# Turning two of six weight blocks from high and low parts, with the transform's work and loads in another order

### What does this kernel compute?

```python
def reference(x, moe_*, moe2_*):
    X = np.fft.fft(np.fft.fft(x, axis=1), axis=2).real     # x: 2 x 3008 x 256, float32
    x = X.reshape(6016, 256)
    gate = 1 / (1 + np.exp(-(x @ w_gate)))                 # 256 x 1536
    x = (gate * (x @ w_val)) @ w_out                       # 1536 x 256
    h = x @ w_in                                           # 256 x 2048
    return (h * np.cos(h)) @ w2_out                        # 2048 x 256
```

### Which lines change?

Four blocks of weights are turned in a row in plain fp32. Blocks 4 and 5, and the table, are split into high and low parts (`split_hi_w` on ScalarE, `split_lo_w` on VectorE), and turned in three fp32r products for each half and side (`turn_split`). Block 3's result has banks 4 and 5. The raw blocks 4 and 5 are fetched earlier among the input tiles; the sixth input tile waits until the fifth has landed. The loads of `todd` wait for the third input tile and then each for the one before it; those of `tev` wait for the last `todd` and for all blocks to be turned, as block 5's parts lie in the same memory. Odd tiles, even parts, and the work of ScalarE and VectorE that belongs to them, stand in another order. Left out of the diff: the places of buffers in memory and the new semaphores.

```diff
@@ -123,9 +126,9 @@
     gh, gl = put("gh", R + 16352, [4, NC], F32R), put("gl", R + 18360, [4, NC], F32R)
     banks = [top.enter_context(nc.psum_tensor(f"bank{i}", [P, 512], F32)) for i in range(8)]
 
-    TURNED = [banks[i:i + 2] for i in (0, 2, 6, 2, 0, 2)]
-    RESTS = (1, 0, 2, 3, 4, 5)
-    FREED = {3: 1, 4: 0, 5: 3}
+    TURNED = [banks[i:i + 2] for i in (0, 2, 6, 4, 2, 0)]
+    RESTS = (1, 0, 3, 2, 4, 5)
+    FREED = {4: 1, 5: 0}
     lows = lambda i, n: 2 * RESTS.index(i) + n + 1
     turns = draw[:, :].rearrange("p (h n) -> p h n", h=HALVES)
     PX, QX, PH, QH = banks[4:8]
@@ -207,11 +211,12 @@
         load_w(2)
         load_x(1)
         load_w(3)
+        load_w(4)
         load_x(2)
-        load_w(4)
+        load_w(5)
         load_x(3)
-        load_w(5)
         load_x(4)
+        sp.wait_ge(x_in[1], 32)
         load_x(5)
         sp.wait_ge(fold_o, XT - 2)
         load_o1(0)
@@ -372,10 +377,11 @@
         for i, t in enumerate((qh, ql)):
             nc.gpsimd.memset(t[96:P, :].bitcast(F32), 0.0).then_inc(blank, 1)
             pool.wait_ge(blank, 1 + i)
-        for m, (done, count) in enumerate(((x_in[1], 16), (x_in[2], 16), (x_in[0], 32))):
-            pool.wait_ge(done, count)
+        for m, done in enumerate((x_in[2], odd_in[0], odd_in[1])):
+            pool.wait_ge(done, 16)
             pool.dma_start(todd[:, m, :, :, :].rearrange("p c s n -> p (c s n)"), todd_in[m]).then_inc(odd_in[m], 16)
-        pool.wait_ge(x_in[1], 32)
+        pool.wait_ge(odd_in[2], 16)
+        pool.wait_ge(w_done, 2 * WCH)
         for i in range(2 * M):
             pool.dma_start(tev[:, i // M, i % M, :, :].rearrange("p c n -> p (c n)"), tev_in[i]).then_inc(ev_in[i], 16)
 
@@ -550,40 +556,53 @@
         act.dma_start(draw[:, :], dtab).then_inc(d_in, 16)
         act.wait_ge(zeros, 2)
         nc.scalar.activation(scrap[:, 0:4], scrap[:, 4:8], ACT.Sigmoid)
+        act.wait_ge(d_in, 16)
+        nc.scalar.activation(dhl[:, 0, :], draw[:, :], ACT.Copy).then_inc(d_hi, 1)
+        def split_hi_w(i):
+            act.wait_ge(w_in[i % 4], 32)
+            nc.scalar.activation(wh[i], wraw[i % 4][:, :], ACT.Copy).then_inc(w_hi, 1)
+
         turned_hi(0)
         turned_hi(1)
         odd_x_hi(0)
         turned_hi(2)
+        turned_hi(3, (0,))
+        split_hi_w(4)
+        turned_hi(3, (1,))
         turned_lo(1)
+        split_hi_w(5)
+        odd_x_hi(1)
         turned_lo(0)
-        odd_x_hi(1)
-        turned_hi(3, (0,))
+        turned_hi(4, (0,))
+        turned_lo(3)
+        turned_hi(4, (1,))
         turned_lo(2)
-        turned_hi(3, (1,))
-        turned_hi(4)
+        turned_hi(5, (0,))
         odd_x_hi(2)
-        turned_lo(3)
+        turned_hi(5, (1,))
+        turned_lo(4)
+        turned_lo(5)
         odd_x_hi(3)
-        turned_lo(4)
-        turned_hi(5)
+        copy_h(0)
         odd_x_hi(4)
-        copy_h(0)
-        turned_lo(5)
 
         def out1_hi(i):
             act.wait_ge(o1_in[i], 16)
+            if i == 1:
+                act.wait_ge(fold_o, XT)
+                act.wait_ge(mid_d, XT)
+                act.wait_ge(xo_lo, XT)
             nc.scalar.activation(wo[:, i, 0, :, :], stage1(i), ACT.Copy, scale=SCALE1).then_inc(o1_hi, 1)
 
-        act.wait_ge(fold_o, XT)
-        out1_hi(0)
         even_copy(0, 0)
+        odd_hi(0, (0,))
         even_copy(0, 1)
-        odd_x_hi(5)
-        odd_hi(0, (0,))
         even_hi(0, 0)
         odd_hi(0, (1,))
+        even_lo(0, 0)
+        out1_hi(0)
         even_hi(0, 1)
-        even_lo(0, 0)
+        odd_x_hi(5)
         even_lo(0, 1)
         even_copy(1, 0)
         copy_h(1)
@@ -818,21 +837,35 @@
         nc.vector.memset(zero[:, :].bitcast(F32), 0.0).then_inc(zeros, 1)
         dve.wait_ge(zeros, 1)
         nc.vector.memset(scrap[:, :], 0.0).then_inc(zeros, 1)
+        def split_lo_w(i):
+            dve.wait_ge(w_hi, i - 3)
+            nc.vector.tensor_tensor(wl[i], wraw[i % 4][:, :], wh[i].bitcast(F32), ALU.subtract).then_inc(w_lo, 1)
+
+        dve.wait_ge(d_hi, 1)
+        nc.vector.tensor_tensor(dhl[:, 1, :], draw[:, :], dhl[:, 0, :].bitcast(F32), ALU.subtract).then_inc(d_lo, 1)
         fold_rows(0)
         fold_cols(0)
         fold_half(0)
-        for i in range(XT - 1):
+        for i in range(XT - 2):
             fold_rows(i + 1)
+            if i == 1:
+                split_lo_w(4)
             fold_quarter(i)
             fold_cols(i + 1)
+            if i == 1:
+                split_lo_w(5)
             odd_x_lo(i)
-            if i == XT - 2:
-                combine(0)
             fold_half(i + 1)
+        combine(0)
+        odd_x_lo(4)
         mirror(0, 0)
+        fold_rows(5)
+        fold_quarter(4)
+        fold_cols(5)
+        mirror(0, 1)
+        fold_half(5)
+        fold_quarter(5)
         odd_x_lo(5)
-        fold_quarter(5)
-        mirror(0, 1)
         odd_rest(0, range(4))
         def out1_lo(i):
             dve.wait_ge(o1_hi, i + 1)
@@ -1034,15 +1067,27 @@
                 pe.wait_ge(d_in, 16)
                 pe.wait_ge(w0_in, 16)
             else:
-                pe.wait_ge(w_in[i % 4], 16 * (i // 4) + 16)
+                pe.wait_ge(w_in[i], 16)
             for n in range(2):
-                if i in FREED:
-                    pe.wait_ge(wt_lo, lows(FREED[i], n))
                 for h in range(HALVES):
                     if i == 0 and h:
                         pe.wait_ge(w_in[0], 16)
-                    done = nc.tensor.matmul(TURNED[i][n][:, :], turns[:, h, n * P:n * P + P], wraw[i % 4][:, h * WCOL:(h + 1) * WCOL],
+                    done = nc.tensor.matmul(TURNED[i][n][:, :], turns[:, h, n * P:n * P + P], wraw[i][:, h * WCOL:(h + 1) * WCOL],
                                             start=h == 0, stop=h == HALVES - 1)
+                done.then_inc(w_done, 1)
+
+        def turn_split(i):
+            dh, dl = (dhl[:, l, :].rearrange("p (h n) -> p h n", h=HALVES) for l in range(2))
+            pe.wait_ge(d_lo, 1)
+            pe.wait_ge(w_lo, i - 3)
+            for n in range(2):
+                pe.wait_ge(wt_lo, lows(FREED[i], n))
+                cols = slice(n * P, n * P + P)
+                for h in range(HALVES):
+                    part = slice(h * WCOL, (h + 1) * WCOL)
+                    nc.tensor.matmul(TURNED[i][n][:, :], dh[:, h, cols], wh[i][:, part], start=h == 0, stop=False)
+                    nc.tensor.matmul(TURNED[i][n][:, :], dh[:, h, cols], wl[i][:, part], start=False, stop=False)
+                    done = nc.tensor.matmul(TURNED[i][n][:, :], dl[:, h, cols], wh[i][:, part], start=False, stop=h == HALVES - 1)
                 done.then_inc(w_done, 1)
 
         def turn_rest(i):
@@ -1056,6 +1101,8 @@
             b, m = i // M, i % M
             pe.wait_ge(xo_lo, i + 1)
             pe.wait_ge(odd_in[m], 16)
+            if i == 0:
+                pe.wait_ge(wt_lo, lows(3, 1))
             for q in qs:
                 if not b and m == 1:
                     pe.wait_ge(wt_lo, lows(2, 1))
@@ -1081,13 +1128,13 @@
                                 done.then_inc(odd_h, 1)
             return done
 
-        def even_part(b, u):
+        def even_part(b, u, ms=range(M)):
             half, w = P // 2, EH[u]
-            for m in range(M):
+            for m in ms:
                 if m == 0 and b:
                     pe.wait_ge(e_lo, 4 * u + 4)
                 elif m == 0:
-                    pe.wait_ge(wt_lo, lows(4 + u, 1))
+                    pe.wait_ge(wt_lo, lows(5 - u, 1))
                 pe.wait_ge(mid_s, b * M + m + 1)
                 pe.wait_ge(mid_d, b * M + m + 1)
                 pe.wait_ge(ev_in[u * M + m], 16)
@@ -1121,29 +1168,28 @@
         pe.wait_ge(zeros, 1)
         for _ in range(WARM):
             nc.tensor.matmul(banks[7][:, :], zero[:, 0:P], zero[:, :], start=True, stop=True)
-        for i in range(3):
+        for i in range(4):
             turn(i)
-        for i in RESTS[0:3]:
+        for i in RESTS[0:4]:
             turn_rest(i)
-        turn(3)
-        turn(4)
+        turn_split(4)
+        turn_split(5)
         odd_tile(0).then_inc(odd_used, 1)
-        turn_rest(3)
         turn_rest(4)
+        turn_rest(5)
         odd_tile(1).then_inc(odd_used, 1)
-        turn(5)
         odd_tile(2)
-        turn_rest(5)
         even_part(0, 0)
         even_part(0, 1)
         odd_tile(3)
-        odd_tile(4)
         for half in range(2):
             even_rest(0, 0, half)
-        odd_tile(5)
+        odd_tile(4)
+        even_part(1, 0, range(2))
         for half in range(2):
             even_rest(0, 1, half)
-        even_part(1, 0)
+        odd_tile(5)
+        even_part(1, 0, range(2, M))
         even_part(1, 1)
         nyq_rows(0)
         for half in range(2):
```

More of the change, by code:

```diff
@@ L81, in build @@
     R = W0 + 8 * F1
-    xin = [put(f"xin{i}", at, [2, 4, ROW]) for i, at in enumerate((R, R + 2064, R + 10784))]
+    xin = [put(f"xin{i}", at, [2, 4, ROW]) for i, at in enumerate((R, R + 2064, R + 12816))]
```

(6 more changed lines are left out.)

### What did one profiled run look like?

The page is one execution under the profiler, slowest core; times in us unless marked ns, Lnnn a source line. Parts: engine busy times, 40 slices in busy tenths (PEclk is TensorE's granted clock), DMA queues, the critical chain, the costliest instruction groups (busy, mean ns, idle before and its releaser), DMA issues.

```text
span 947.7 us, 14322 instructions
## 1 busy us (share of the span) xinstructions
PE 942.1 (99%) x4136; PEld 767.9 (81%) x4136; DVE 738.5 (78%) x1153; ACT 590.6 (62%) x1082; POOL 649.1 (68%) x526
## 2 busy tenths in 40 slices
PE   9999999999999999999999999999999999999998
PEld 4778888888888888888888888888888888888886
DVE  5979988888888888998766766777676667667666
ACT  4655445445455445555677777677767767777765
POOL 3138778888888799799476666756756665775452
PEclk9999999999999999999999999999999999999999
DMA  9720111211210301213600200110020011001001
GB/s 364 243 90 1 34 45 45 84 43 44 83 66 22 126 33 51 97 43 125 252 1 1 87 1 1 44 44 1 1 87 0 1 44 44 1 1 44 1 1 44
DMA packets 23937, 55.53 MB, mean 59 GB/s; under 512 B 7838, under 2 KB 14762, under 8 KB 23114
## 3 DMA queue, kind: packets, MB, share of 16 engines
q1 hardware_dynamic: 22780, 51.10, 14.9%
q0 software_dynamic: 960, 3.54, 1.0%
q10 hardware_dynamic: 144, 0.26, 0.1%
HBM read 34.66 MB, written 20.24 MB: 58 GB/s over the span
## 4 chain that ended last, share of the span: by engine, by line
PE 98%; DVE 1%; POOL 0%; issue 0%; ACT 0%; DVEq 0%; ACTq 0%; POOLq 0%
PE bank L1215 24%; PE bank L1155 20%; PE bank L1235 9%; PE bank L1237 9%; PE bank L1236 9%; PE bank L1191 7%; PE bank L1192 7%; PE bank L1193 7%; PE bank L1044 2%; PE bank L1072 1%; PE bank L1098 1%; PE bank L1078 0%; PE bank L1123 0%; PE bank L1052 0%; PE bank L1102 0%
## 5 line engine op out<-in xcount | busy, mean ns | idle before, releaser
L446 POOL TENSOR_TENSOR gl<-gv,gh 128x502 fp32r<-128x502 f32 x189 | 241.9, 1291 | 183.1 <-ACT gh L695 183.1
L428 POOL TENSOR_TENSOR al<-act_,ah 128x502 fp32r<-128x502 f32 x144 | 189.7, 1339 | 4.8 <-ACT ah L601 4.7
L956 DVE TENSOR_TENSOR gv<-sn,bank 128x502 f32<-128x502 f32 x192 | 129.7, 676 | 51.2 <-ACT sn L687 48.8
L948 DVE SCALAR_TENSOR_TENSOR rem<-rnd,bank 128x502 f32<-128x502 int32 x192 | 125.5, 674 | 55.8 <-ACT rnd L680 55.4
L695 ACT ACTIVATE gh<-gv 128x502 fp32r<-128x502 f32 x192 | 118.5, 617 | 80.8 <-DVE gv L956 80.6
L423 POOL TENSOR_TENSOR act_<-gate,val 128x502 f32<-128x502 f32 x72 | 112.9, 1568 | 67.1 <-DVE val L892 61.4
L601 ACT ACTIVATE ah<-act_ 128x502 fp32r<-128x502 f32 x144 | 89.5, 625 | 108.1 <-PE bank L1193 47.0
L687 ACT ACTIVATE sn<-rem 128x502 f32<-128x502 f32 x192 | 119.0, 620 | 51.8 <-DVE rem L948 51.8
L1235 PE MATMUL bank<-gh,wo 128*128 128x502 f32 x380 | 148.6, 391 | 0.1
L1237 PE MATMUL bank<-gh,wo 128*128 128x502 f32 x380 | 148.1, 390 | 0.0
L1236 PE MATMUL bank<-gl,wo 128*128 128x502 f32 x380 | 147.9, 389 | 0.0
(11 more groups left out here) (127 smaller groups left out, 1634.7 us busy)
## 6 DMA issues: line engine op xcount, KB each, us to landing
xin<-xq SPq DMA_DIRECT2D x6, 1032.0 KB, 11.5
x_d<-xr SPq DMA_DIRECT2D x6, 1004.0 KB, 3.8
xr<-x_d SPq DMA_DIRECT2D x6, 1004.0 KB, 4.8
out<-yo SPq DMA_DIRECT2D x10, 502.0 KB, 2.8
wo_d<-wot SPq DMA_DIRECT2D x8, 512.0 KB, 2.6
wo<-wo_d SPq DMA_DIRECT2D x8, 512.0 KB, 4.9
w_d<-w2t SPq DMA_DIRECT2D x4, 896.0 KB, 4.7
w2b<-w_d SPq DMA_DIRECT2D x8, 448.0 KB, 6.1
```

The source lines that it names most:

```text
L428: nc.gpsimd.tensor_tensor(al[:, f % 2, s, :], act_[:, s, :], ah[:, f % 2, s, :].bitcast(F32), ALU.subtract).then_inc(a_lo, 1)
L446: nc.gpsimd.tensor_tensor(gl[:, e, :], gv[:, e, :], gh[:, e, :].bitcast(F32), ALU.subtract).then_inc(g_lo, 1)
L956: nc.vector.tensor_tensor(gv[:, e, :], sn[:, e % 2, :], bank_of(q, (C11, C12, C22, CHAIN)[e]), ALU.mult).then_inc(gvs, 1)
```

### How fast was the old version?

| | before |
|---|---|
| median of 3 runs | 949.29 us (949.24 to 949.52) |
| the profiled execution | 949.54 us, span 947.7 us |
| TensorE matmul busy | 942.1 us, 99% |
| VectorE busy | 738.5 us, 78% |
| ScalarE busy | 590.6 us, 62% |
| GpSimd busy | 649.1 us, 68% |
| chain that ended last | TensorE 98%, VectorE 1% |

### What happened to the run time?

| | before | after |
|---|---|---|
| median of 5 runs | 949.29 us (949.06 to 949.52) | 956.75 us (955.89 to 959.82) |
| the profiled execution | 949.54 us, span 947.7 us | 957.07 us, span 955.3 us |
| TensorE matmul busy | 942.1 us | 943.1 us |
| chain that ended last | TensorE 98%, VectorE 1% | TensorE 95%, DMA 3%, issue 1%, VectorE 1% |

A forecast was written before the change was run, and what follows sets the result against it. TensorE was taken to bound the first 57 us. The even part starts 3.6 us later, less some tenths of a ScalarE wait: 3.2 us on 949.3 us gives 952.5 us, range 947.5 to 955.5 us.

The forecast's parts named there:

- The main cause: Before the even part: odd tables fetched one after another, even tables behind the third; 3.6 us later start; slower, chance 0.63.
- The saving on the matmuls: Turns of weight blocks 3, 4 and 5 on TensorE: 10.6 us now, 9.1 us then, 1.5 us less.
- tables that land in time: Other side: tables land in about 5 us each, only the matmul saving and smaller later wait count; 947.6 us.
- the term for the third odd table: Third load of the odd chain: 4 us with the queues nearly to itself, landing at about 36.8 us.
- the first table: First odd table: asked for when the third input tile lands, about 17.8 us; takes 7.5 us, landing at about 25 us.
- The second: Second odd table, fetched after the first: estimated at 7.5 us, landing at about 32.5 us.
- the even table: Even tables wait for the third odd table, need 3 to 6 us more: about 40 us, when the even part starts.
- what follows it: After the even part's start: same work, shorter by some tenths of a wait of ScalarE, making 3.2 us in all.
- The hole in the DMA traffic: Follow-up rival near 25 to 28 us: sixth input tile's wait costs the time; without it 950 to 952 us; no chance given.

### Why the direction of the prediction held, and its size did not

The prediction said 952.5 us, with a range from 947.5 to 955.5 us; 956.75 us was measured.

**The main cause was named rightly.** The change asks for the three odd tables one after another, and for the even tables only when the last odd one has landed. In the changed kernel TensorE finished what it had at 29.96 us, then waited 2.96 us for the second table, 3.28 us for the third and 0.27 us for the first even table, and the even part began at 43.67 us instead of 36.42 us. With the old waits of the odd tables put back, the even tables behind the turned blocks alone, and everything else of the change kept, the kernel took 947.74 us: the chained loads cost 9.0 us of 956.75 us. In the kernel before they cost 8.1 us alone (957.26 against 949.17 us). Most of it is the chain of the odd tables (7.7 us, 955.40 us with it alone), a smaller part the even tables' link (1.9 us, 949.61 us with it alone); the two overlap.

**The saving on the matmuls was sized rightly, but its close agreement with the time is partly luck.** The work was forecast to shrink by 1.5 us, from 10.6 us to 9.1 us for three blocks of weights, as twelve single-pass products of 512 columns take 2.8 us where a plain block takes 3.5 us. In the changed kernel the two blocks turned from high and low parts took 5.56 us (21.24 to 26.80 us), 2.8 us each. With the old waits of the odd tables, the time was 1.4 us below the kernel before (947.74 against 949.17 us), near the 947.6 us forecast for tables that land in time, and the even part began 1.45 us earlier (34.97 against 36.42 us). These 1.45 us are not the forecast's 1.5 us, though. In that profile these two blocks took 6.0 us and TensorE waited 0.70 us before the first of them, so blocks 3, 4 and 5 took 10.1 us with the wait instead of 10.6 us. The first three blocks, whose work is the same, took 1.1 us less (about 10.3 us, from 13.73 us for four, against 11.44 us), and the odd tiles 0.2 us more. In the kernel before, the first products had taken up to 1.06 us each, where later ones take 0.59 us. The profiles with the change have such a slow start too, of 0 to 1.1 us, so nothing shows that the change removes it.

The chain of waits of the kernel before has the first three blocks:

```profile
5.24 11.44 PE bank L1044 x24
```

**The step that failed is the term for the third odd table.** It was set at 4 us, on the argument that it "has the queues nearly to itself". In the changed kernel it took 6.56 us, 2.6 us more and the largest part of the miss of 4.25 us, and in none of the five kernels that load the odd tables one after another did it take under 4.8 us. The DMA traffic while it was on its way shows that it was not alone: the three slices from 33.25 to 38.5 us have 305, 268 and 102 GB/s, 1.18 MB in 5.25 us, and the table is 0.77 MB of that. The sixth input tile had landed by then (asked for at 26.0 us, 4.9 us on its way), but part of the first layer's output weights, asked for at 28.6 us and 5.5 us on its way, ran into it, and the weights' last row followed at 35.6 us, in four-byte pieces. Company alone does not explain the time. In the kernel that keeps the odd chain but not the even tables' link, the third table had the same neighbours and the even tables besides (six of 190 KB), and took 4.89 us. With the row's fetch held back it took 5.47 us; in the kernel before with the chained loads 4.9 us, and without the sixth input tile's wait 6.7 us. Why it takes 6.6 us in one kernel and 4.9 us in another stays open: there is one profile of each. As the Trainium skill has it ("DMA: Bandwidth & Descriptors", Anatomy of one DMA), a load from GpSimd's queue takes about 2.0 us plus its bytes at 436 GB/s; for 770,048 bytes that would be an estimate of 3.8 us. The trace does not reach it: the fastest odd table here took 4.9 us.

**Smaller terms add up to the rest.** The chain started later than forecast: the first table was asked for at 18.94 us, not 17.8. The forecast had read that moment from the kernel before, but the change fetches weight block 4 ahead of the third input tile. With the old order of loads the request behind that tile came at 17.7 and 17.82 us, with the new order at 18.66 to 19.25 us in six kernels. The first table landed at 26.43 us, forecast 25. The second took 6.1 us instead of 7.5 us and landed at about 32.8 us, forecast 32.5, the third at 39.67 us, forecast 36.8 (32.5 + 4 is 36.5), and the even table at 43.54 us. Its forecast, 40 us, was the low end of the stated 3 to 6 us behind the third table; it landed 3.9 us behind it. So the even part was 7.25 us late, not 3.6 us. And what follows it did not get shorter by 0.4 us, as forecast, but longer by 0.3 us: from the start of the even part to the first product of the first layer's output it was 27.80 us before (36.42 to 64.22) and 28.08 us after (43.67 to 71.75). The chains of waits before and after have that product:

```profile
64.22 0.46 PE bank L1191
```

```profile
71.75 0.46 PE bank L1237
```

The 0.3 us lie in the first four products of the even part, which took 0.95 us after the wait and 0.65 us before. The wait of 0.5 us for ScalarE in this stretch did not go away: the steps before it moved with the even part. It stayed in the kernel with the old waits too. The even part was 3.65 us later than forecast, and what follows it 0.7 us longer: 4.35 us together, beside a miss of 4.25 us.

**What was not in the sum at all is TensorE's clock.** After its waits the granted clock was 0.50 in the stretch from 34 to 36 us and about 0.6 from 40 to 44 us, that is 1.2 GHz of 2.4 for much of the time. In the profiled execution this cost next to nothing, because the chain ran through the loads, and the clock was at 1.00 again from 44 us, just behind the start of the even part. Even the 0.95 us of its first four products are mostly no matter of the clock: with the even tables' link alone they took 0.88 us behind a wait of 1.56 us, at 1.00. It does cost where the half clock falls on matmuls of the chain. With the chained odd tables alone, odd tile 2 took 3.62 us at the half clock, 2.04 us before. With the sixth input tile's wait taken out, the even part began at 43.85 us, 0.2 us later than with it, but odd tile 3 only at 50.40 us, 1.8 us later than the changed kernel's 48.62 us: its clock was 0.50 to 46 us. The two profiled executions differ by as much, 958.91 against 957.07 us. This fits the spread of the runs: 3.9 us over five runs with the change, 0.5 us over five and 1.5 us over thirteen for the kernel before. That the clock makes the spread was not tried.

**What was not the cause.** The hole in the DMA traffic that the sixth input tile's wait leaves (243 and 90 GB/s where 400 is usual) costs nothing that shows: without the wait the hole is gone, and the time was 957.03 us. The kernel that took 947.74 us has the wait as well.

### What carries over to other kernels?

A load that waits for the one before it pays the whole time from issue to landing each time: three tables of 0.77 MB in a row took 20.7 us (18.94 to 39.67 us), while in the kernel before two under way at once were in time although each took 8.5 to 10.0 us. So count a chain of loads link by link, from the first moment at which it can start, at the landing times seen under the same traffic, and hold it against the moment at which the consumer is ready. Where the consumer is TensorE and always busy, count the waits twice: once for themselves, and once for the slow clock behind them, if matmuls and not loads come next on the chain (here 1.6 us on one odd tile).

### What did the runs show of the hardware?

In the changed kernel TensorE's granted clock stayed at 1.00 from 30 to 32 us, where no matmul ran, and was 0.50 from 34 to 36 us, when it was busy again after 3 us without work; the first products of odd tile 1 took 0.33 us each, those from 34 us on 0.51 us. The half clock thus lagged behind the idle time that it followed, and the work after it paid. It came back at different moments in much the same stretch: the even part that began at 43.67 us had the full clock, and the one that began at 43.85 us, with the sixth input tile's wait taken out, had 0.50 to 46 us and 0.64 to 48 us. Of this clock, "the default state is throttled, and activity releases the throttle", says the Trainium skill ("TensorE: Matmul & The Clock Gate", Part 1: The HAM clock gate). The traces agree: the same engine fell to 0.50 behind waits and came back to 1.00 under steady matmuls, and its mean was 1.000 in the kernel before, which had no such waits. There the first products took up to 1.06 us each, where later ones took 0.59 us, although the profile gives the granted clock as 1.00 from the start: look at the length of the matmuls too.

A busy DMA share is not traffic. From 36 to 40 us, while TensorE mostly stood still for the third table, the changed kernel moved 177 and 19 GB/s at busy shares of 0.91 and 0.54, where 407 GB/s went with a share of 1.05 from 30 to 32 us. The fetch in four-byte pieces, 24 KB in all, was under way then; that it took the share was not measured by itself.
